# Order of maximum, mask, exp, threshold and normalising in the first attention rows of a fused attention and two-MLP kernel

### Which function is being tuned?

```python
def _attn_ref(q, k, v, tau):                       # batch 4, heads 8, seq 576, head_dim 64
    scores = scale * np.matmul(q, k.transpose(0, 1, 3, 2))
    thresh = np.max(scores, axis=-1, keepdims=True) - tau
    scores = np.where(scores >= thresh, scores, -1000000000.0)
    scores = scores - np.max(scores, axis=-1, keepdims=True)
    attn = np.exp(scores)
    attn = attn / (np.sum(attn, axis=-1, keepdims=True) + 1e-09)
    return np.matmul(attn, v)
...
x = attn_out.transpose(0, 2, 1, 3).reshape(2304, 512)
h = x @ w_in1                                      # 512 -> 2048
x = (h * (1.0 / (1.0 + np.exp(-1.702 * h)))) @ w_out1
h = x @ w_in2
out = (h * np.tanh(softplus(h))) @ w_out2          # 2304 x 512
```

### What was edited?

Three orders are changed in the loops of three engines, for the steps up to FRONT + 2 = 18. VectorE: the maximum of step n stands ahead of the mask and reciprocal of step n-1, and no longer behind them. ScalarE: exp of step n stands at the head of the step (behind tanh of MLP pieces), also at steps 17 and 18, ahead of the transposes' copy, the copy of attention times v, the split of x and normalising; in steps 0 to 16 nothing of these stood ahead of it before. GpSimd: threshold and share of step n stand ahead of normalising step n-1. From step 19 on VectorE and ScalarE have the old order, and GpSimd doesn't normalise. No instruction is added or removed, and all waits stay.

```diff
@@ ScalarE
                 if n < FRONT + 3:
+                    if n >= 0:
+                        act_exp(act, n)
                     if n == FRONT + 1:
                         act_p_hi(act, n - 2)
                     if n == FRONT + 2:
...
                     if n - 1 >= FRONT:
                         act_norm(act, n - 1)
-                    if n >= 0:
-                        act_exp(act, n)
                     if 2 <= n != FRONT + 1:
                         act_p_hi(act, n - 2)
@@ VectorE
             for n in range(-1, N + 4):
+                if 0 <= n < FRONT + 3:
+                    dve_max(dve, n)
                 if 0 <= n - 1 < N:
                     dve_mask(dve, n - 1)
                     dve_inv(dve, n - 1)
...
                 if n == FRONT + 2:
                     dve_pv(dve, H - 1)
-                if 0 <= n < N:
+                if FRONT + 3 <= n < N:
                     dve_max(dve, n)
@@ GpSimd
             for n in range(-1, N):
+                if n >= 0:
+                    pool_row(pool, n)
                 if 1 <= n <= FRONT:
                     pool_norm(pool, n - 1)
-                if n >= 0:
-                    pool_row(pool, n)
```

### What did one profiled run look like?

One profiled execution on the slowest core, in us unless ns is written; L12 is line 12 of the kernel. 1 busy time (PEld: TensorE's weight loads), 2 busy tenths in 40 slices (PEclk: granted clock), 3 DMA queues, 4 the chain that ended last, 5 costly groups with the idle time before them and its releaser, 6 DMA issues. The chain is left out here.

```text
span 1117.7 us, 19896 instructions
## 1 busy us (share of the span) xinstructions
PE 1093.8 (98%) x7740; PEld 1001.3 (90%) x7740; DVE 690.6 (62%) x1295; ACT 704.4 (63%) x939; POOL 271.6 (24%) x446
## 2 busy tenths in 40 slices
PE   8899999999999999999999999999999999999998
PEld 6587888999899999999998999998989998898997
DVE  5987787777778777877775434773544435254333
ACT  4788887767777677777774223583664447465453
POOL 3667753343444343433330000000000000000000
PEclk9999999999999999999999999999999999999999
DMA  4654442232232331332320105310000100000000
GB/s 115 186 165 144 130 121 83 67 95 74 85 92 86 93 87 57 108 103 61 91 74 16 38 20 199 114 57 29 29 29 1 37 21 29 29 29 29 1 29 29
DMA packets 61182, 80.46 MB, mean 72 GB/s; under 512 B 6561, under 2 KB 46497, under 8 KB 61089
## 3 DMA queue, kind: packets, MB, share of 16 engines
q1 hardware_dynamic: 61088, 79.19, 23.4%
HBM read 65.54 MB, written 13.63 MB: 71 GB/s over the span
## 5 line engine op out<-in xcount | busy, mean ns | idle before, releaser
L542 DVE SCALAR_TENSOR_TENSOR e_buf<-ps_s,neg_thr,e_buf 128x576 f32<-128x576 f32 x144 | 117.7, 817 | 84.0 <-ACT e_buf L511 77.9
L618 PE MATMUL ps_r<-x_hi,wi_lo 128*128 128x256 f32 x544 | 157.8, 290 | 1.2 <-DVE x_lo L691 1.2
L618 PE MATMUL ps_r<-x_lo,wi_hi 128*128 128x256 f32 x544 | 153.6, 282 | 0.0
L618 PE MATMUL ps_r<-x_hi,wi_hi 128*128 128x256 f32 x544 | 153.6, 282 | 0.0
L800 DVE COPY hidden<-ps_s 128x768 f32<-128x768 f32 x48 | 45.8, 957 | 164.8 <-PE ps_s L733 164.8
L829 ACT ACTIVATE m_lo_raw<-m_lo_raw 128x1536 f32<-128x1536 f32 x24 | 35.7, 1488 | 164.0 <-DVE m_lo_raw L807 164.0
L523 ACT COPY pt<-ps_t 128x640 f32<-128x640 f32 x144 | 99.9, 694 | 57.8 <-PE ps_t L478 56.0
L638 PE MATMUL ps_r<-g_hi,wo_lo 128*128 128x256 f32 x464 | 135.5, 292 | 0.0
L638 PE MATMUL ps_r<-g_hi,wo_hi 128*128 128x256 f32 x464 | 131.0, 282 | 0.0
L638 PE MATMUL ps_r<-g_lo,wo_hi 128*128 128x256 f32 x464 | 131.0, 282 | 0.0
L584 POOL TENSOR_SCALAR neg_thr<-neg_max,tau_sb 128x1 f32<-128x1 f32 x144 | 69.6, 484 | 250.3 <-DVE neg_max L535 250.3
(11 more groups left out here) (104 smaller groups left out, 2734.0 us busy)
## 6 DMA issues: line engine op xcount, KB each, us to landing
k_ll_raw<-in_k SPq DMA_DIRECT2D x64, 288.0 KB, 2.8
v_raw<-in_v SPq DMA_DIRECT2D x64, 160.0 KB, 2.8
wi_lo_raw<-in_moe_w_in SPq DMA_DIRECT2D x16, 512.0 KB, 4.0
wo_lo_raw<-in_moe_w_out SPq DMA_DIRECT2D x16, 512.0 KB, 4.2
q_raw<-in_q SPq DMA_DIRECT2D x32, 192.0 KB, 3.0
x_scratch<-y_acc SPq DMA_DIRECT2D x9, 512.0 KB, 3.3
x_lo_raw<-x_scratch SPq DMA_DIRECT2D x6, 768.0 KB, 4.7
out_rows<-rows_out SPq DMA_DIRECT2D x18, 256.0 KB, 2.1
```

The source lines that it names most:

```text
L542: dve.scalar_tensor_tensor(out=e, in0=scores(n), scalar=neg_thr[:, c], in1=e, op0=ALU.is_le, op1=ALU.mult, accum_out=row_sum[:, c]).then_i ...
L618: mm = pe.matmul(bank[:, part * CH:(part + 1) * CH], wi[w][:, k, f * P:(f + 1) * P], x[:, k, :], start=t == 0, stop=t == 3 * KT - 1)
```

### How fast was the old version?

| | |
|---|---|
| median of 3 runs | 1119.94 us (1119.37 to 1120.67) |
| profiled execution, its own time | 1119.47 us |
| its span | 1117.7 us |
| PE busy | 1093.8 us (98%) |
| PEld busy | 1001.3 us (90%) |
| DVE busy | 690.6 us (62%) |
| ACT busy | 704.4 us (63%) |
| POOL busy | 271.6 us (24%) |

### What was expected?

Up to step 17 the ring of one attention row bounds the kernel, not TensorE. +1.0 us for seven pairs, about 0.5 back from earlier thresholds, about 0.7 at steps 16 to 18: +1.2, 1121.1 us, 8 in 10 between 1118.6 and 1123.4.

### Did it help?

The edit hardly moved the run time (-0.19%).

| | before | after |
|---|---|---|
| median of 20 runs each | 1120.43 us | 1118.26 us |
| lowest to highest | 1119.3 to 1122.25 | 1117.55 to 1119.17 |
| ratio | | 0.9981 (95% interval 0.9975 to 0.9987) |

The kernel is 0.19% faster, 2.2 us. 1.2 us slower had been forecast.

The account below looks back on a forecast made before the run.

Parts of the forecast that it names:

- steps 16 to 18: VectorE nearly full; a maximum of 0.74 us precedes the mask freeing scores, so the first MLP matmul comes about 0.7 us later.
- the steps up to 15: Attention rows before VectorE is nearly full: +1.0 us over seven two-step turns, less about 0.5 us from thresholds coming earlier.
- pairs of steps: Two successive attention steps: 2.89 + 2.62 = 5.51 us against 5.36 before, +0.15 each, +1.0 us for seven.
- earlier thresholds: GpSimd's thresholds, moved ahead of normalising, give back about 0.5 us.
- the new ring: Chain in an attention row: mask of row n-1 frees the bank for scores n+1, but stands behind maximum n; 2.6 to 2.7 us.
- scores to maximum: Time from a row's scores on TensorE to its maximum on VectorE, put at 1.01 us.
- the other term: Time from a row's maximum to the mask behind it on VectorE, the reduction alone, put at 0.66 to 0.74 us.
- TensorE's uninterrupted step: Every second step TensorE runs scores, attention times v, fillers, transposes and scores without a pause, 2.89 us.
- What passes on: Later stages are full on TensorE and pass any shift on.
- The strongest way to the other side: Exp and threshold waits vanish in steps 9 to 18, 0.3 us a step: 1117.3 us; faster by over 0.2% had 0.11.

### Why was the prediction wrong?

The kernel became 2.2 us faster (1118.26 against 1120.43 us), and 1.2 us slower was forecast. The main cause of the gain: the new order takes one maximum ahead at the very start, where VectorE had nothing else to do, and where the order goes back to the old one that maximum, its exp and its threshold are already done, so a mask need not wait for them. With the new order in steps 0 and 1 alone the second mask began 1.13 us after the first in place of 2.69; the lead of 1.56 us stood in every later step of the trace, and the kernel took 1118.22 us against 1119.41. In the whole change the order goes back only behind step 18, and by then the lead has been made and spent several times; there a second cause adds to it, a weight split on VectorE that no longer falls together with GpSimd's normalising (0.51 us).

The step that failed most is the one on steps 16 to 18: put at 0.7 us lost, measured at 1.21 us won. The other is the steps up to 15: put at 0.5 us lost (1.0 for pairs of steps, less 0.5 for earlier thresholds), measured at 0.42 us won.

- **Which ring would close: right.** The forecast had scores, maximum and mask as the new ring, since the scores of step n+1 need the bank that the mask of step n-1 frees and that mask stands behind maximum n. The trace shows this in the first steps: maxima that wait 0.48 to 0.56 us for TensorE, and masks that begin 0.67 us behind them.
- **Its size: too long by 0.2 us a turn.** Forecast 2.6 to 2.7 us, measured 2.36 to 2.44. The mis-sized term is scores to maximum, 1.01 us forecast, 0.80 measured. It had been taken from the only maximum that waited for nothing else, and that was the first of the kernel, whose scores open the work. In the same place the other seven traces have 0.88 to 1.45 us. In steps 1 to 4 the shorter turn gave 1.13 us where the forecast had none. (The lower bound of the other term, 0.66 us from maximum to mask, stands in none of the rows named for it, which have reductions of 0.74 and 0.76; 0.67 and 0.68 were measured.)
- **Pairs of steps: 1.0 us of loss forecast, none measured as a rate.** The forecast added TensorE's uninterrupted step of 2.89 us to a ring of 2.62. Measured were 2.88 and 2.48 us, 5.36 for the pair, the time of the old order. A loss was there, elsewhere: the first step with attention times v, with three fillers, takes TensorE 3.33 us (scores at 16.20 and 19.53) and took 0.66 us of the lead. From step 8 to step 11 0.83 us more went, 0.61 of it at the masks of steps 10 and 11. Ahead of them VectorE splits a weight, and in the new order this work stands ahead of the maximum that the mask and then TensorE wait for. The two splits took 1.04 and 0.98 us, 0.84 and 0.69 before, and the first waited 0.42 us for ScalarE's part.
- **Steps 16 to 18: the sign was wrong.** Forecast was a first MLP matmul 0.7 us later, because a maximum of 0.74 us goes ahead of the mask that frees scores. Measured was the first MLP matmul 1.63 us earlier (1.99 as the traces have it), and 1.21 us of this came between step 15 and step 19. The forecast priced what was put ahead and gave no price to what was thereby already done: at the end of the new order the mask of step 18 no longer stood behind any maximum, and the lead grew by 0.58 us at that mask, of which 0.27 went again at the next. At step 16 it grew by 0.78 us, and at step 17 by 0.12. Before, VectorE's weight split ahead of the mask of step 16 had taken 1.20 us beside GpSimd's normalising of 1.12 us, and the mask had waited 0.18 us for the threshold; after, the split took 0.69 and the mask waited for nothing. The Trainium skill ("SBUF — State Buffer", section "SBUF: two separate sides") says that a VectorE operation with two SBUF inputs and a GpSimd operation that reads SBUF exclude one another at a shared pair of ports; the two lengthened durations agree. All eight traces go the same way at this step: the split took 1.20 or 1.21 us in the five where normalising had begun ahead of it, and 0.69 in the three where the split began first. But no run took the collision away alone.
- **Entering late costs, leaving gives.** With the new order in steps 13 to 18 alone the trace lost 0.59 us up to step 15 and won 1.22 after it, and the time was 1118.99 against 1119.31 us, within the error. The mask of step 12, the first behind the next maximum, came 0.30 us later; most of the rest is a weight split of 1.20 us in place of 0.69 ahead of the mask of step 15. At step 0 the entry is free.
- **GpSimd: undersized.** The forecast put 0.5 us to earlier thresholds. With GpSimd's order alone put back the kernel took 1119.6 us against 1119.31, so all of the gain hangs on it. The threshold behind normalising is a ring too, of 2.51 us in the first steps, and from step 13 on VectorE's splits are longer in this order as well (up to 1.20 us in place of 0.69). Since the parts don't add, no single number is its share.
- **What passes on: right.** From step 19 on the lead was constant, 1.63 us in steps 19 and 22, and the end moved with it.
- **The strongest way to the other side** was given as vanished waits of 0.3 us in each of steps 9 to 18 and 1117.3 us. The waits did vanish, but they had been 1.93 us in all before, at seven of the ten masks. The time came near, but not by their sum: from step 8 to step 15 the lead shrank from 0.79 to 0.42 us.

The sum as measured, against before: steps 1 to 4 -1.13 us, steps 5 to 15 +0.71, steps 16 to 19 -1.21, together -1.63. The medians of the runs moved by 1.65 and 2.2 us in two sessions, the 2.2 probably with clock falls of the executions before in it. Open remains how much of the whole change's lead is the maximum taken ahead and how much the split that no longer collides, as no run keeps the one without the other. Open is also why the time up to the first mask varies by 0.8 us from one execution to another, in every order; it limits how well a trace's lead can be set against the medians. For the same reason it is not shown that the new order in steps 0 to 4 alone (1117.69 us) is better or worse than the whole change (1117.66).

### What carries over to other kernels?

When an order of work is changed for a stretch only, price three things: the rate inside it, the entry, and the exit. In this kernel work taken ahead was free where the engine was idle anyway, cost 0.30 us where it was entered in mid-stream, and was paid back where the old order resumed, as the old ring started with its first links already done. A term of a ring should not be taken from the first turn of a kernel; take its bounds from several places, and look which side-work of the engine moves into the ring, and beside which work of another engine it comes to stand: here one weight split took 0.69 or 1.20 us.

### What was not expected of the hardware?

The granted TensorE clock fell to 0.50 (1.2 GHz) for some microseconds in some executions of one and the same kernel and not in others. In the one after it was low from about 38.8 to 42.2 us, from within a pause of 1.17 us of TensorE on. The same kernel run again has the same pause and kept 1.00 there. First the scores behind the pause in the trace with the fall, then in the one without:

```profile
38.99 1.33 PE L449 MATMUL ps_s<-k_ll_raw,q_raw 64*128 64x144 f32 x8 [1.17 <-DVE e_buf L542]
```

```profile
38.75 0.76 PE L449 MATMUL ps_s<-k_ll_raw,q_raw 64*128 64x144 f32 x8 [1.17 <-DVE e_buf L542]
```

The mean clock was below 1.000 in 7 of 33 and 5 of 21 executions before, in 2 of 20 and 5 of 11 of the whole change, and in none of 11 with the new order in steps 0 to 8; no run shows what decides it. In the trace after, the masks from step 19 on were 0.14 us ahead of before, and 1.63 us in the one without that fall, so one fall cost 1.5 us here. That is most of the whole gain, and a single profile would have told of no change.
